# Matmuls of the identity ahead of the first tiles of an attention and two-MLP kernel

**Profiler page.** How to read it: one execution, slowest core, us unless ns; L and a number is a source line. 1 busy time by engine, 2 the same in 40 slices (tenths; PEclk the granted TensorE clock), 3 DMA queues, 4 the chain that set the end, 5 groups by cost and what they waited for, 6 DMA issues and landing times.

```text
span 1211.4 us, 20301 instructions
## 1 busy us (share of the span) xinstructions
PE 1190.9 (98%) x7898; PEld 1017.2 (84%) x7898; DVE 604.3 (50%) x1272; ACT 316.6 (26%) x615; POOL 300.2 (25%) x415
## 2 busy tenths in 40 slices
PE   6999999999999999999999999999999999999998
PEld 5877877788888888888888888889989988998997
DVE  5364463763754754746643251165634643562552
ACT  5442111121220221221221121134323332442422
POOL 4572143451542441632603051040000000000000
PEclk9999999999999999999999999999999999999999
DMA  9563153563563552643601811211110210201001
GB/s 235 121 127 69 48 118 73 124 146 69 113 138 90 124 119 67 155 98 81 154 11 44 194 38 35 77 37 53 62 44 1 79 70 9 79 36 44 1 10 70
DMA packets 260767, 98.79 MB, mean 82 GB/s; under 512 B 227968, under 2 KB 238208, under 8 KB 260672
## 3 DMA queue, kind: packets, MB, share of 16 engines
q1 hardware_dynamic: 195104, 66.49, 22.4%
q0 software_dynamic: 12192, 24.99, 7.4%
q10 hardware_dynamic: 53376, 6.02, 3.5%
HBM read 64.36 MB, written 33.03 MB: 80 GB/s over the span
## 4 chain that ended last, share of the span: by engine, by line
PE 96%; DVE 1%; ACT 1%; issue 0%; DMA 0%; ACTq 0%; POOL 0%; SPq 0%; DVEq 0%
PE acc L1520 24%; PE hid L1505 24%; PE acc L1368 16%; PE hid L1368 9%; PE side L1368 9%; PE side L1417 3%; PE side L1377 3%; PE side L1469 2%; PE side L1453 1%; PE hid L1377 1%; PE side L1410 1%; PE side L1396 0%; DMA k_pro<-in_k 0%; PE acc L1442 0%; PE side L1382 0%
## 5 line engine op out<-in xcount | busy, mean ns | idle before, releaser
L1122 DVE SCALAR_TENSOR_TENSOR hidl<-hid,hidh 128x512 fp32r<-128x512 f32 x108 | 74.2, 687 | 199.6 <-ACT hidh L899 199.6
L1520 PE MATMUL acc<-hidh,w2h 128*128 128x512 f32 x432 | 170.7, 395 | 0.1
L1520 PE MATMUL acc<-hidh,w2l 128*128 128x512 f32 x432 | 168.3, 390 | 0.0
L1520 PE MATMUL acc<-hidl,w2h 128*128 128x512 f32 x432 | 168.3, 390 | 0.0
L899 ACT ACTIVATE hidh<-hid 128x512 fp32r<-128x512 f32 x108 | 64.6, 598 | 368.2 <-PE hid L1505 365.5
L1505 PE MATMUL hid<-uh_a,w1h 128*128 128x512 f32 x240 | 95.0, 396 | 2.2 <-DVE ul_a L1119 2.2
L1520 PEld LDWEIGHTS acc<-hidh,w2h 128*128 128x128 f32 x432 | 81.1, 188 | 18.1 <-DVE hidl L1122 0.8
L1520 PEld LDWEIGHTS acc<-hidh,w2l 128*128 128x128 f32 x432 | 81.1, 188 | 17.1
L1520 PEld LDWEIGHTS acc<-hidl,w2h 128*128 128x128 f32 x432 | 81.1, 188 | 16.2
L1505 PE MATMUL hid<-uh_a,w1l 128*128 128x512 f32 x240 | 93.6, 390 | 0.0
L1505 PE MATMUL hid<-ul_a,w1h 128*128 128x512 f32 x240 | 93.5, 389 | 0.0
(11 more groups left out here) (317 smaller groups left out, 2687.0 us busy)
## 6 DMA issues: line engine op xcount, KB each, us to landing
x2l_raw<-x_scratch SPq DMA_DIRECT2D x32, 256.0 KB, 4.9
out<-out_tile SPq DMA_DIRECT2D x32, 256.0 KB, 2.0
vn<-in_v POOLq DMA_DIRECT2D x126, 64.0 KB, 2.5
kn<-in_k SPq DMA_DIRECT2D x448, 16.0 KB, 2.1
p_scratch<-prob POOLq DMA_DIRECT2D x24, 256.0 KB, 2.8
prob<-p_scratch POOLq DMA_DIRECT2D x96, 64.0 KB, 2.7
u_scratch<-x_nat SPq DMA_DIRECT2D x24, 256.0 KB, 2.1
qn<-in_q ACTq DMA_DIRECT2D x324, 16.0 KB, 2.2
```

The lines of the kernel that those rows point to most:

```text
L1122: return nc.vector.scalar_tensor_tensor(lo, src, 0.0, hi.bitcast(F32), op0=ALU.max, op1=ALU.subtract)
L1520: last = nc.tensor.matmul(acc[:, c, :], w, x, start=(f == 0 and e == 0), stop=(f == KF - 1 and e == len(ops) - 1))
```

**Timings so far.**

| what | us |
|---|---|
| median of 3 runs | 1212.78 (1212.44 to 1213.66) |
| profiled execution, own time | 1213.17 |
| its span in the trace | 1211.4 |
| TensorE (PE) busy | 1190.9 (98%) |
| VectorE (DVE) busy | 604.3 (50%) |
| ScalarE (ACT) busy | 316.6 (26%) |
| GpSimd (POOL) busy | 300.2 (25%) |
| PE share of the chain that ended last | 96% |
| PE busy in 0 to 4, 4 to 8, 8 to 12, 12 to 16 us | 0.00, 1.94, 3.04, 3.06 |
| PE busy in 16 to 20, 20 to 24, 24 to 28, 28 to 32 us | 3.51, 3.12, 3.39, 4.00 |

**Task.**

```python
# q, k, v: (8, 8, 576, 64); x becomes (8, 576, 512)
scores = scale * matmul(q_c, k_c^T)          # per chunk of 64 tokens
attn = softmax(scores);  x = matmul(attn, v_c)
h = relu(x^T @ w_tok1) @ w_tok2;  u = x + h^T
x = u + relu(u @ w_ch1) @ w_ch2              # 512 -> 1536 -> 512
h = relu(x @ w_in)                           # 512 -> 1024
u, v = h[..., :512], h[..., 512:]
gated = u * (w_spatial @ layernorm(v) + b_spatial)
out = gated @ w_out
```

**Change tried.** A new kind of job, KP.n, issues n matmuls of the 128x128 fp32 identity by itself into a half bank of PSUM that no other job has yet used, and which MP.0 starts afresh. They stand in TensorE's list: 8 ahead of TK.0, 2 ahead of SC.0, 2 ahead of SC.1, 2 ahead of TK.2 and 4 ahead of SC.2. They wait for no semaphore of their own; the list as a whole still starts when the identity is written. No other engine's list changes.

```diff
-    PRO_PE = jobs(0, "TK.0 TQ.0 SC.0 TQ.1 TK.1 SC.1 TK.2 TQ.2 SC.2 PT.0 TQ.3 PV.0 TK.3 PT.1 SC.3 TQ.4 TK.4 PT.2 SC.4 "
+    PRO_PE = jobs(0, "KP.8 TK.0 TQ.0 KP.2 SC.0 TQ.1 TK.1 KP.2 SC.1 KP.2 TK.2 TQ.2 KP.4 SC.2 PT.0 TQ.3 PV.0 TK.3 PT.1 SC.3 TQ.4 TK.4 PT.2 SC.4 "
                      "PV.1 PV.2 MP.0 PT.3 MP.1 PV.3 PT.4 MP.2 PV.4 MP.3 M.0 M.1 XT.0 XT.1 UA.0 UA.1 XT.2 XT.3 UA.2 UA.3")
-    PRO = [job for job in PRO_PE if job[0] not in ("MP", "XT")]
+    PRO = [job for job in PRO_PE if job[0] not in ("MP", "XT", "KP")]
@@
-                if kind == "MP":
+                if kind == "KP":
+
+                    for n in range(t):
+                        nc.tensor.matmul(hid[:, 1, 0:P], ident[:, :], ident[:, :], start=True, stop=True)
+                elif kind == "MP":
```

**Estimate beforehand.** The prediction took the first token product's wait for the token weights, landing near 20.8 us, as the bound: at most 22.71 - 20.8 = 1.9 us gained, so 1212.8 - 1.9 = 1210.9 us, range 1209.5 to 1213.1.

**Outcome.** Run time stayed within half a per cent, up by 0.25%.

The change makes the kernel slower: 1216.84 us (median of 8 runs, 1215.05 to 1217.57) against 1213.40 us for the kernel before in 8 runs of its own; the ratio is 1.0025, 95% interval 1.0015 to 1.0036. The forecast was 1210.9.

The account below looks back on a forecast made before the run.

Parts of the forecast that it names:

- theory G: From the experiments, not the prediction: TensorE runs out of fetched instructions every 256 and starves until the next 16 KB fetch.
- The new matmuls fall into idle stretches, and the clock rises early: Before TK.0, SC.0, SC.1, SC.2: fast clock from about 6 us; some nine pieces take about 0.45 us less each.
- the 0.22 to 0.45 estimated: Ahead of TK.0: estimated us for one added matmul while slow, so eight end before k lands at 5.44 us.
- about 1 us can be gained: At TK.2, which ran at 13.20: k should land near 12.2, so about 1 us, plus 0.5 for its own transposes.
- The loads keep their times: First 21 us: load times unchanged; third tile's k, issued at 5.23 us, should land near 12.2.
- At most 1.9 us come through: First token product waits for cast t1h at 22.71; its weights land near 20.8, so at most 1.9 us gained.
- TensorE is nearly gapless behind it, so that they are kept: Behind the first token product, at 27.06: the 1.9 us gained are kept to the end, giving 1210.9.
- The cast of the token weights that was to start at 20.8: Cast t1h, at 22.71 before, could start once the last part of the token weights lands near 20.8.
- The way to the other side: Clock falls back in load waits; matmuls ahead of TK.2 and SC.2 run slow: 1.5 us slower, 1214.3; slower chance 0.04.

**Why the prediction was wrong.**

**Main cause.** The change adds eighteen matmuls of the identity, and they cost as instructions: 72 more, ahead of everything else. With each of them cut to one column, which leaves the instruction stream and takes away much of the array's work (the early eight took 1.86 us instead of 3.78) and most of the early clock (up from 11.2 to 14.6 us and then from 21.4, where the change had it up from 7.2 to 24.3), the kernel took 1216.64 us against 1213.95, a ratio of 1.0022 (1.0013 to 1.0031) where the change had 1.0025 (1.0015 to 1.0036). Their own time isn't in the path: in the trace of the changed kernel TensorE still waits 0.17 to 1.14 us behind each group of them, and a kernel with 37 instead of eighteen lost no more (ratio 1.0012).

One thing that the traces show of this is stops of TensorE, all but one in the middle of a group, at fixed counts of instructions, and each of them ends behind a fetch. That TensorE has then used up one piece and waits for the next is theory G's reading; no view of the trace shows it. The place of the stop moved with the count: it stood behind the 30th, 26th and 10th matmul of the same group with 32, 40 and 72 instructions more, the 72 being semaphore increments in one kernel and matmuls in another. Counted from TensorE's first matmul, every stop stands behind matmul 214 or 336 to 340 of the stream (the increments counted as matmuls with their weight loads), and TensorE goes on 2.4 to 3.1 us behind the start of a fetch. In a second trace of the changed kernel this is the step with no releaser behind three transposes:

```profile
30.63 0.27 PE L1458 MATMUL acc<-ident,prob 128*128 128x128 f32 x1 [0.75 <-issue]
```

It was 0.75 us there, 1.69 in the one-column kernel, and 2.53 us in another group of one with 148 instructions more. The first trace of the changed kernel has no such stop: it came to this matmul 3.4 us behind the fetch, held up by late loads and a slow clock. So the stops are one way in which the instructions cost; late loads behind an early fetch and a longer wait at 80 us, both below, are the others, and how much each costs is not shown. With the channel weights' loads held back to about 25 us, so that the queues ran empty, the fetch behind this stop began at 26.2 instead of 28.1 us and the stop was gone. But with the loads held back in both kernels the change still cost 2.28 us (1215.79 against 1213.51), and its trace has a stop of 1.26 us at an earlier place.

**Step by step.**

- *The new matmuls fall into idle stretches, and the clock rises early.* Right. By the times of its matmuls TensorE ran at the faster rate, four transposes in 0.60 to 0.66 us, from 7.2 us in one trace and 6.3 in the other instead of 20.7, and the transposes of the first probabilities (PT.0) took 0.63 us instead of 1.09. A matmul of the identity took 0.47 us while slow, a little more than the 0.22 to 0.45 estimated; the eight were done when k landed all the same.
- *At TK.2, the transposes of the third tile's k, about 1 us can be gained, since k lands near 12.2.* Wrong. The landing was worked out from the median of four loads; the trace of the changed kernel has TensorE waiting 1.14 us for it and starting at 13.08, 0.12 us sooner than before. PT.0 gained 0.58 us.
- *The loads keep their times.* This is the step that failed first. In the two traces of the changed kernel the last tile's k landed 8.9 and 8.7 us after its issue, in those of the kernel before 6.6 and 6.3, and TensorE waited 1.63 and 1.45 us for q of that tile. In both an instruction fetch started at 14.9 to 15.0 us, in the kernel before at 20.8, and SyncE's issue behind it was stretched (kernel before, then changed kernel, timelines of the load queue):

```profile
15.66 0.64 SPq L598 DMA_DIRECT2D k_pro<-in_k  x1
```

```profile
15.49 1.81 SPq L598 DMA_DIRECT2D k_pro<-in_k  x1
```

  The same went with it in the kernel with fp32r matmuls (fetch at 15.2, issue 1.96 us). With a fetch at 19.5 to 20.4, q of the last tile was on time and k up to 1.2 us late; with one at 5.8 to 5.9, the very first loads were 0.8 us late. Issues of 1.4 to 2.6 us stand from 3.6 to 13.5 us in both kernels with no fetch among them, so a long issue by itself is no sign of a fetch. The packet at 15.0 us took 1.4 us (4.4% of 16 engines' time in 14 to 16 us); why an issue is longer behind it was not shown, only that the two go together.
- *At most 1.9 us come through, and TensorE is nearly gapless behind it, so that they are kept.* Wrong at both ends. The cast of the token weights that was to start at 20.8 waited for its load until 22.98. And where its load was not late, the work ahead of it on ScalarE came later than 20.8: with the ten later matmuls alone the cast started at 21.68 without a wait, so the term was 1.0 us and not 1.9. Nor is a gain at the first token product kept: in that kernel the product started at 26.02 instead of 27.06, but the first channel product at 45.35 instead of 45.40, since a wait of 0.51 us for VectorE and a stop of 0.40 us lie between.
- *The way to the other side: the clock falls back in the waits for loads, and six slow matmuls stand in the path, 1214.3.* Right in sign, not in cause. The six ran fast (two in 0.71 us, four in 1.06), and waits of 1.14 and 0.68 us were left behind them. The clock did fall back in one trace of the changed kernel, from 24.3 to 31.1 us, and what it cost shows between the last tile's transposes of k and the first token product: 4.39 us, and 2.91 in the trace where the clock stayed up. At the first channel product 1.1 us of the difference is left (47.79 and 46.70), since the second trace has the stop of 0.75 us and a wait of 0.49 that the first has not; it is 1.3 us late without any fall. In the trace with the fall TensorE was busy for 2.02 us in 20 to 24 us; in the other, with 2.22 us busy there, the clock stayed up. What lets it fall was not shown.

**A second place.** At 80 us TensorE waits for softmax of the second sequence, which hangs on a row of loads that ScalarE issues from 66 to 72 us. Here six of them took 2.78 us in the kernel before, with no fetch among them, and in the kernel with the ten later matmuls, with a fetch at 70.1, 3.71 us (timelines of ScalarE's queue, 66 to 76 us):

```profile
69.15 2.78 ACTq L945 DMA_DIRECT2D qn<-in_q  x6
```

```profile
69.10 3.71 ACTq L945 DMA_DIRECT2D qn<-in_q  x6
```

One of the six takes 1.42 us there instead of 0.45, which is the 0.93 us by which TensorE's wait grew. In eleven traces one of ScalarE's issues from 67 to 75 us took 1.1 us or more behind a fetch; TensorE's wait was 1.9 to 3.0 us in them, and in six the clock was then at half for 3.4 us, from between 81.9 and 85.1 us on. In the other seven it was 1.4 to 1.8 us, also where an issue at 66.3 us was stretched to 1.57. The kernel before, traced a second time, met it too (fetch at 72.0, wait 2.96 us, 1216.69 us for that run), so its time has this in it as well. In its two traces the changed kernel lost 0.5 and 0.7 us here against the first trace of the kernel before.

**Open.** What sets the moment at which a fetch begins. The second one came 2.9 and 3.2 us behind the stop ahead of it with the queues empty and 5.4 to 6.0 with them full; but the first one fell anywhere from 15 to 20 us with the same stream (15.0 in the changed kernel, 18.2 with another order of loads, 20.1 with one column), and at 15.2 in the kernel with fp32r matmuls, which adds 34 instructions only. How the 3.4 us between the medians divide between late loads, stops, the clock and the wait at 80 us differs from trace to trace. That a fetch delays loads was read from traces that agree, not isolated. None of the variants beat the kernel before; holding back the channel weights in it gave 0.9994 (0.9985 to 1.0003), which is no difference.

**What to carry to other kernels.**

Instructions that "run in a wait" weren't free here: the kernel with ten one-column matmuls placed in waits took 1216.55 us against 1213.95. So count them: from 32 added instructions to 40 and to 72 a stop of TensorE moved forward by 4 and by 16 matmuls, and later fetches began at other times (72.06 us in the kernel before, 71.32 with these ten). Before a warm-up is credited with the time of the slow instructions, look whether a load or another engine ends the wait behind each of them. To tell what added work costs, run it once with the same instructions and as little work in them as they allow, and look in the trace how much time they still take. And test a cure in both kernels: the held-back loads looked like one (ratio 1.0007) until they were put into the kernel before as well, against which the change still cost 2.28 us.

**What the runs showed of the hardware.**

- Stops of TensorE in the first 34 us, "<-issue", of 0.15 to 2.53 us, each with a packet of q8 that starts 2.4 to 3.1 us before the stop ends: in twelve of fifteen traces of kernels that added 32 to 256 instructions and in none of the three with TensorE's list as before. All stand inside a group but the one of 2.28 us ahead of SC.4.
- The stops have two places in the stream, behind matmul 214 and behind matmul 336 to 340, which are 122 to 126 matmuls apart or, with their weight loads, 244 to 252 instructions; with 72 instructions more the places are the 10th matmul of the fourth tile's scores (SC.3) and the third transpose of its probabilities (PT.3).
- An increment of a semaphore on TensorE's queue took about 0.15 us: 72 of them filled 1.5 to 12.5 us.
- One issue of a 16 KB load on ScalarE's queue took 0.45 us, and 1.42 us behind an instruction packet at 70.1 us; TensorE's wait ten us later grew by 0.93 us.
- A group of matmuls of the fp32 identity, 128 columns: 0.47 us each while slow (eight in 3.78), 0.26 when fast (four in 1.06). With one column and 64 x 64 weights it still takes 0.23 us (eight in 1.86) or 0.25 (four in 1.01).
